# Routing logits summed by head during attention, sticky scan on two partitions, ranks in one accumulation

**Profile.** The page is one execution under the profiler, slowest core; times in us unless marked ns, Lnnn a source line. Parts: engine busy times, 40 slices in busy tenths (PEclk is TensorE's granted clock), DMA queues, the critical chain, the costliest instruction groups (busy, mean ns, idle before and its releaser), DMA issues. The chain is left out here.

```text
span 746.2 us, 10437 instructions
## 1 busy us (share of the span) xinstructions
PE 650.7 (87%) x3742; PEld 517.4 (69%) x3743; DVE 412.6 (55%) x705; ACT 352.0 (47%) x530; POOL 306.6 (41%) x192
## 2 busy tenths in 40 slices
PE   3999999999999887119899999999387899699998
PEld 1666666666666487019889999899265678588886
DVE  6677767876776323405346554561378876622222
ACT  4777777777777532005335553351346455522100
POOL 5471552734600055335156644560355655733200
PEclk9999999999999965558999999999788999989999
DMA  9106154162460083146477556700442102122311
GB/s 296 58 0 220 22 198 150 70 219 75 145 246 1 1 310 141 71 154 210 156 258 239 197 209 220 260 30 31 160 164 71 56 1 85 43 85 85 112 43 56
DMA packets 50975, 96.09 MB, mean 129 GB/s; under 512 B 16624, under 2 KB 16624, under 8 KB 50928
## 3 DMA queue, kind: packets, MB, share of 16 engines
q1 hardware_dynamic: 48720, 88.38, 34.5%
q0 software_dynamic: 1920, 6.29, 2.4%
q10 hardware_dynamic: 288, 0.79, 0.3%
HBM read 69.23 MB, written 26.21 MB: 128 GB/s over the span
## 5 line engine op out<-in xcount | busy, mean ns | idle before, releaser
L862 POOL TENSOR_TENSOR w_lo<-stage,w_hi 128x1024 fp32r<-128x1024 f32 x28 | 84.7, 3041 | 90.2 <-ACT w_hi L857 90.1
L299 DVE TENSOR_REDUCE scores<-scores 128x1 f32<-128x768 f32 x96 | 92.6, 965 | 42.9 <-PE scores L394 41.9
L240 ACT COPY probs_t<-turned 128x768 f32<-128x768 f32 x96 | 76.6, 798 | 58.1 <-PE turned L403 57.7
L248 ACT ACTIVATE probs<-scores,bias,scale 128x768 f32<-128x768 f32 x96 | 95.3, 993 | 12.7 <-DVE bias L306 12.3
L403 PE MATMUL turned<-ident,probs 128*128 128x128 f32 x576 | 80.7, 277 | 5.7 <-ACT probs_t L240 5.7
L403 PEld LDWEIGHTS turned<-ident,probs 128*128 128x128 f32 x576 | 67.1, 142 | 17.5 <-issue 15.2
L951 PE MATMUL up<-xt_hi,w_lo 128*128 128x256 f32 x256 | 74.5, 291 | 2.3 <-issue 2.3
L951 PE MATMUL up<-xt_hi,w_hi 128*128 128x256 f32 x256 | 74.4, 291 | 2.0 <-DVE xt_lo L904 2.0
L951 PE MATMUL up<-xt_lo,w_hi 128*128 128x256 f32 x256 | 74.2, 290 | 0.0
L415 PE MATMUL pv<-probs_t,v_in 128*64 128x384 f32 x384 | 72.3, 498 | 0.9 <-ACT probs_t L240 0.9
L394 PE MATMUL scores<-k_aug,q_aug 76*128 76x384 f32 x192 | 60.1, 395 | 7.4 <-DVE k_aug L292 4.9
(11 more groups left out here) (164 smaller groups left out, 1344.8 us busy)
## 6 DMA issues: line engine op xcount, KB each, us to landing
stage<-in_w SPq DMA_DIRECT2D x64, 512.0 KB, 4.6
wt_raw<-in_w_tok SPq DMA_DIRECT2D x12, 768.0 KB, 4.4
x_slots<-zeros SPq DMA_DIRECT2D x7, 1024.0 KB, 9.0
y_slots<-zeros SPq DMA_DIRECT2D x7, 1024.0 KB, 11.2
q_raw<-in_qT SPq DMA_DIRECT2D x16, 384.0 KB, 5.3
k_raw<-in_kT SPq DMA_DIRECT2D x14, 384.0 KB, 6.0
x_in<-x_slots SPq DMA_DIRECT2D x10, 512.0 KB, 5.0
y_slots<-y_out SPq DMA_DIRECT2D x8, 512.0 KB, 2.8
```

What stands on the lines that cost most here:

```text
L240: nc.scalar.copy(probs_t[j % 2][:, a, :, t % 3 * P:(t % 3 + 1) * P].rearrange("k (b n) q -> k b n q", b=2), turned[:, :, 0:HALF].rearrange ...
L248: nc.scalar.activation(probs[g % 3][:].rearrange("p (b n) -> p b n", b=2), scores[g % 2][:, :, 0:HALF], ACT.Exp, bias=bias[:, pair, a, t:t ...
L299: nc.vector.tensor_reduce(neg_max[g % 2], scores[g % 2][:, :, 0:HALF], AX.XY, ALU.max, negate=True).then_inc(s_neg, 1)
L862: name.tensor_tensor(w_lo[w][:, r, :], stage[:, r, :], w_hi[w][:, r, :].bitcast(F32), ALU.subtract).then_inc(done, 1)
```

**Old kernel.**

| | before |
|---|---|
| time, median of 3 runs | 745.25 us |
| lowest to highest | 743.82 to 746.28 us |
| time of the profiled execution | 747.97 us |
| its span | 746.2 us |
| TensorE busy | 650.7 us (87%) |
| VectorE busy | 412.6 us (55%) |
| ScalarE busy | 352.0 us (47%) |
| GpSimd busy | 306.6 us (41%) |
| mean granted TensorE clock | 0.931 of full speed |

**Reference program.**

```python
x = np.ascontiguousarray(attn_out.transpose(0, 2, 1, 3)).reshape(B, S, H * D)
...
logits = np.einsum('bsd,de->bse', x, w_gate)
local_gate = 1.0 / (1.0 + np.exp(-np.einsum('bsd,de->bse', x, w_local).squeeze(-1)))
out = np.zeros((B, S, D), dtype=np.float32)
for b in range(B):
    prev_e = -1
    for s in range(S):
        fresh_e = int(np.argmax(logits[b, s]))
        if s == 0 or local_gate[b, s] < 0.5:
            e = fresh_e
        else:
            e = prev_e if prev_e >= 0 else fresh_e
        prev_e = e
        ls = logits[b, s] - logits[b, s].max()
        p = np.exp(ls)
        p /= p.sum() + 1e-09
        h = np.maximum(x[b, s] @ w1[e], 0.0)
        out[b, s] = p[e] * (h @ w2[e])
```

**Modification.** The matrix products with the gate weights move into attention: `w_heads` holds, for each head of a pair, the gate weights with zeros for the other head, so that `out_t` times `w_heads` gives the unscaled logits of each head; VectorE scales them into `parts`, and a sum over the heads replaces the second turning of x. The constants of routing are written by GpSimd at the start of attention. The rows of sticky flags and of fresh experts lie on two partitions, one for each batch, instead of end to end on one. The rank comes from two products accumulated in one bank, and the units of each expert from comparisons. GpSimd no longer splits weights in routing: VectorE splits all 8 pieces of expert 0 after the gate values, ScalarE makes their high parts after its two routing steps, and of expert 1 only 4 pieces are loaded in routing and the other 4 at the start of the experts. The diff is cut to its core; removed lines that the listing above shows are mostly left out.

```diff
@@ -40,7 +45,63 @@
...
+class Route:
+    def __init__(self, nc, ctx):
+        def sb(name, shape, dt=F32):
+            return ctx.enter_context(nc.sbuf_tensor(name, shape, dt, side="right"))
+        self.w_route = sb("w_route", [P, NPAIRS // B, E + 1])
+        self.w_heads = sb("w_heads", [P, NPAIRS // B, 2, E + 1])
+        self.parts = sb("parts", [P, NC, E + 1, H])
+        self.logits = sb("logits", [P, NC, E + 1])
+        self.iota = sb("iota", [P, E], I32)
+        self.e_rev = sb("e_rev", [P, E])
+        self.limits = sb("limits", [P, E, NC // 2])
+        self.units = sb("units", [P, E + 1])
+        self.ones_e = sb("ones_e", [P, E])
+        self.resets = sb("resets", [P, E, NC])
+        self.ident_b = sb("ident_b", [P, P], BF16)
+        self.not_before = sb("not_before", [P, P], BF16)
+        self.ones_b = sb("ones_b", [P, P], BF16)
+def routing_constants(nc, pool, route, ident, s_w, s_route):
+    n_done = [0]
+    def done(ins):
+        n_done[0] += 1
+        ins.then_inc(s_route, 1)
+    done(nc.gpsimd.memset(route.w_heads[:], 0.0))
+    done(nc.gpsimd.iota(route.iota[:], pattern=[[1, E]], base=0, channel_multiplier=0))
+    done(nc.gpsimd.memset(route.not_before[:], 0.0))
+    done(nc.gpsimd.memset(route.resets[:], 1.0))
+    pool.wait_ge(s_route, 4)
+    done(nc.gpsimd.tensor_scalar(route.e_rev[:], route.iota[:], -1.0, float(E), ALU.mult, ALU.add))
+    done(nc.gpsimd.affine_select(out=route.not_before[:], in_=route.not_before[:], compare_op=ALU.is_gt, fill=-1.0, base=0,
+                                 pattern=[[1, P]], channel_multiplier=-1))
+    done(nc.gpsimd.memset(route.resets[:, :, 0:1], 0.0))
+    done(nc.gpsimd.memset(route.ones_b[:], 1.0))
+    done(nc.gpsimd.memset(route.ones_e[:], 1.0))
+    done(nc.gpsimd.memset(route.units[:, 0:1], 0.0))
+    for n in range(NC // 2):
+        done(nc.gpsimd.memset(route.limits[:, :, n], float(UNIT * n) if n > 0 else -1.0))
+    done(nc.gpsimd.tensor_copy(route.ident_b[:], ident[:]))
+    pool.wait_ge(s_w, 32)
+    for a in range(2):
+        rows = slice(a * D, a * D + D)
+        pool.wait_ge(s_route, n_done[0])
+        done(nc.gpsimd.tensor_copy(route.w_heads[rows, :, a, :], route.w_route[rows, :, :]))
+    assert n_done[0] == ROUTE_CONSTANTS
+    pool.wait_ge(s_route, ROUTE_CONSTANTS)
...
@@ -77,6 +138,8 @@
     turned = ctx.enter_context(nc.psum_tensor("turned", [P, 2, 512], F32))
     pv = ctx.enter_context(nc.psum_tensor("pv", [P, 512], F32))
     side = ctx.enter_context(nc.psum_tensor("side", [P, 512], F32))
+    head_logits = side[:, HALF:HALF + 3 * 2 * (E + 1)]
     s_const_ld = sem("s_const_ld")
     s_const = sem("s_const")
@@ -206,6 +271,7 @@
...
         pool.wait_ge(s_khi, 2)
+        routing_constants(nc, pool, route, ident, s_w, s_route)
...
@@ -328,6 +394,23 @@
             nc.vector.tensor_tensor(x_of(pair, tiles), side[:, 0:HALF].rearrange("q (t a d) -> q t a d", t=3, a=2),
                                     recip[:, :, tiles].rearrange("q a t -> q t a").unsqueeze(3).to_broadcast([P, 3, 2, D]),
                                     ALU.mult).then_inc(s_norm, 1)
+        def normalise_logits(j):
+            pair, half = divmod(j, 2)
+            dve.wait_ge(s_ot, j + 1)
+            dve.wait_ge(s_rec, 2 * pair + 2)
+            tiles = slice(3 * half, 3 * half + 3)
+            c = pair // 4 * T + 3 * half
+            h = pair % 4 * 2
+            nc.vector.tensor_tensor(route.parts[:, c:c + 3, :, h:h + 2].rearrange("q t e a -> q t a e"),
+                                    head_logits.rearrange("q (t a e) -> q t a e", t=3, a=2),
+                                    recip[:, :, tiles].rearrange("q a t -> q t a").unsqueeze(3).to_broadcast([P, 3, 2, E + 1]),
+                                    ALU.mult).then_inc(s_norm, 1)
+        def first_logits():
+            dve.wait_ge(s_norm, 2 * PARTS_OF_PAIRS // 2)
+            nc.vector.tensor_reduce(route.logits[:, 0:T, :], route.parts[:, 0:T, :, :], AX.X, ALU.add).then_inc(s_some, 1)
         dve.wait_ge(s_qk[0][0], 32)
         nc.vector.tensor_copy(k_aug[0][0][0:D, :], k_raw[0][0][0:D, :]).then_inc(s_kaug, 1)
@@ -354,7 +437,10 @@
             if n == 2 and 0 < pair <= NPAIRS:
                 reciprocals(pair - 1)
             if g >= NORM_LAG and (g - NORM_LAG) % 6 == 0 and (g - NORM_LAG) // 6 < PARTS_OF_PAIRS:
+                normalise_logits((g - NORM_LAG) // 6)
                 normalise((g - NORM_LAG) // 6)
+                if (g - NORM_LAG) // 6 == PARTS_OF_PAIRS // 2:
+                    first_logits()
     @block.tensor
     def _(pe):
@@ -375,7 +461,7 @@
...
             j = max(0, (g - TURN_LAG + 5) // 6)
             if j > 0:
-                pe.wait_ge(s_norm, j)
+                pe.wait_ge(s_norm, 2 * j)
         def score(g):
             pair, a, t = place(g)
@@ -419,6 +505,11 @@
         def turn_out(j):
             pe.wait_ge(s_oev, j + 1)
+            if j == 0:
+                pe.wait_ge(s_route, ROUTE_CONSTANTS)
+            for n in range(3):
+                nc.tensor.matmul(head_logits[:, n * 2 * (E + 1):(n + 1) * 2 * (E + 1)], out_t[j % 2][:, n * P:(n + 1) * P],
+                                 route.w_heads[:, j // 2 % 4, :, :].rearrange("p a e -> p (a e)"), start=True, stop=True)
             for n in range(3):
                 last = nc.tensor.transpose(side[:, n * P:(n + 1) * P], out_t[j % 2][:, n * P:(n + 1) * P], ident[:])
             last.then_inc(s_ot, 1)
@@ -519,60 +609,40 @@
...
+    banks = ps("banks", [P, 6, 512])
+    rows = [banks[0:B, 2 * n:2 * n + 2, :].rearrange("b k c -> b (k c)")[:, 0:S] for n in range(2)]
+    experts_ps = banks[:, 4, 0:NC]
+    rank_ps = banks[:, 5, 0:E * NC]
+    count_ps = banks[:, 4, NC:NC + E]
+    s_keep = sem("r_keep")
     s_ch = sem("r_ch")
+    s_fresh = sem("r_fresh")
     s_rows = sem("r_rows")
     s_srow = sem("r_srow")
     s_scan = sem("r_scan")
     s_cols = sem("r_cols")
     s_hot = sem("r_hot")
+    s_upto = sem("r_upto")
     s_cnt = sem("r_cnt")
     s_pos = sem("r_pos")
     s_dif = sem("r_dif")
@@ -582,28 +652,21 @@
     @block.sync
     def _(sp):
         for r in range(NP):
             load_piece(sp, w1, w2, stage, s_st, 0, r)
-        for r in range(NP):
+        for r in range(EARLY_PIECES):
             sp.wait_ge((s_wlv, s_wlp)[r % 2], r // 2 + 1)
             load_piece(sp, w1, w2, stage, s_st, 1, r)
         sp.wait_ge(s_sc, 16 * NC)
     @block.gpsimd
     def _(pool):
-        nc.gpsimd.iota(iota_i[:], pattern=[[1, E]], base=0, channel_multiplier=0).then_inc(s_cp, 1)
-        nc.gpsimd.memset(before[:], 1.0).then_inc(s_cp, 1)
-        nc.gpsimd.memset(ones_b[:], 1.0).then_inc(s_cp, 1)
-        pool.wait_ge(s_cp, 2)
-        nc.gpsimd.affine_select(out=before[:], in_=before[:], compare_op=ALU.is_gt, fill=0.0, base=0,
-                                pattern=[[1, P]], channel_multiplier=-1).then_inc(s_cp, 1)
-        for r in range(NP):
-            pool.wait_ge(s_wh, r + 1)
-            nc.gpsimd.tensor_tensor(w_lo[0][:, r, :], stage[:, r, :], w_hi[0][:, r, :].bitcast(F32),
-                                    ALU.subtract).then_inc((s_wlv, s_wlp)[r % 2], 1)
+        pool.wait_ge(s_ch, 1)
+        nc.gpsimd.tensor_scalar(keep[:, 0, :], logits[:, :, E], STICKY, None, ALU.is_ge).then_inc(s_keep, 1)
+        pool.wait_ge(s_keep, 1)
+        nc.gpsimd.memset(keep[0:1, 0, 0:NC:T], 0.0).then_inc(s_keep, 1)
+        pool.wait_ge(s_keep, 2)
+        nc.gpsimd.tensor_scalar(new[:], keep[:, 0, :], -1.0, 1.0, ALU.mult, ALU.add).then_inc(s_keep, 1)
         pool.wait_ge(s_clear, 2 * 16 * (NHEADS // 2))
         pool.wait_ge(s_pos, 1)
         for c in range(NC):
@@ -614,22 +677,13 @@
     @block.scalar
     def _(act):
-        def piece_high(r):
+        act.wait_ge(s_rows, 1)
+        nc.scalar.copy(keep_row[:], rows[0]).then_inc(s_srow, 1)
+        act.wait_ge(s_dif, 1)
+        nc.scalar.activation(expo[:], expo[:], ACT.Exp).then_inc(s_exp, 1)
+        for r in range(NP):
             act.wait_ge(s_st[r], 16)
             nc.scalar.copy(w_hi[0][:, r, :], stage[:, r, :]).then_inc(s_wh, 1)
-        for c in range(0, NC, 2):
-            act.wait_ge(s_tp, c + 1)
-            if c >= 2:
-                act.wait_ge(s_lg, c - 1)
-            nc.scalar.copy(x_t[0][:], x_tp[0]).then_inc(s_ev_a, 1)
-            piece_high(c // 2)
-        for r in range(NC // 2, NP):
-            piece_high(r)
-        act.wait_ge(s_rows, 1)
-        nc.scalar.copy(sticky_row, rows[:, 0, :, :].rearrange("a b n -> a (b n)")).then_inc(s_srow, 1)
-        act.wait_ge(s_dif, 1)
-        nc.scalar.activation(expo[:], is_top[:], ACT.Exp).then_inc(s_exp, 1)
     @block.vector
     def _(dve):
@@ -641,69 +695,45 @@
             ins.then_inc(s_ch, 1)
             dve.wait_ge(s_ch, n_chain[0])
...
+        def of_tiles(ap):
+            return ap.unsqueeze(1).to_broadcast([P, NC, E])
+        link(nc.vector.tensor_reduce(logits[:, T:NC, :], route.parts[:, T:NC, :, :], AX.X, ALU.add))
```

(153 more changed lines are left out.)

12 lines of the change are left out of this document (removed).

**Effect.** Faster: a run takes 3.7% less time than it did.

The kernel takes 717.04 us (median of 4 runs, 716.12 to 718.9) against 744.88 us (4 runs): a ratio of 0.9629 with a 95% interval of 0.961 to 0.9649, faster. The profiled execution took 716.68 us, its span is 714.9 us. The profiled execution of before (747.97 us) lay 3 us above its median, so the spans differ by 31.3 us where the medians differ by 27.8.

What follows compares the result with a forecast made beforehand. Routing was taken as a serial stretch of 47.2 us and attention as bound by TensorE. Sum: 745.25 - 35.5 (routing) + 6 (products in attention) + 1.25 (slower stores) = 717 us, range 709 to 727 us.

Steps and rivals of the forecast that it cites:

- the large term: Routing, last scaling to first store: 47.2 us falls to 11 to 12 us, saving 35 to 36 us.
- The main cause: Routing: a serial stretch of 47.2 us that every later stage waits for; the second turning with its products goes.
- the fourth stretch: Experts' first product to the end: no term of its own in the sum; pieces left for later should cost nothing.
- The chain to the first store: Routing after the change: head sum, short steps, products, scan of about 1.7 us, onehot, counting, slots; 11 to 12 us.
- A slow comparison: Routing: a 2.43 us comparison in a run of quarter-microsecond steps, counted among what the change removes.
- The products in attention: Attention, on TensorE, the limiting engine: 48 added products of 18 columns at 0.13 us each, 6 us in all.
- The stretch after the first store: First store to experts' first product, 25.1 us: chain stays; stores may slow by 1 to 2 us.
- two suspects: Routing's stores: early loads of expert 1 and VectorE's work may slow them by 1 to 2 us.
- these pieces: Pieces of expert 1 left for later loading: should cost nothing.
- Each low part: VectorE beside the stores: eight low parts, 1.9 us each at most, 15.2 us, fitting before the experts begin.

Runs made afterwards that it cites:

- old chain: Changed kernel with routing's constants, keep and fresh steps, one row of 1,536, prefix and totals, units and ranks as in the kernel before; 730.98 us.

**Why the prediction came out right, and which of its terms did not.**

The forecast was 717 us and the kernel takes 717.04. The direction and the large term held. That the sum met its number to the microsecond was luck: misses of opposite sign cancelled.

**The main cause held.** The forecast saw routing as a serial stretch and took the second turning of x, with its products, to be what the change removes. Shown: with the turning and its products alone put back in routing the kernel took 741.1 us, 24.1 us more. There TensorE was busy 28.08 of 29 us at a granted clock of 0.55 between attention and the logits (before: 28.32 of 29.56 us at 0.55), and the stores need the slots that are worked out from these logits. That this stretch is gone is the main cause of the gain.

**It needs the other parts.** With the logits moved alone the kernel took 738.0 us, a gain of 8.1 of 28 us: ScalarE's high parts of expert 0 held the sticky row until 284.4 us, and the long chain behind it let the first store start at 297.4 us; GpSimd split until 293.1. With only the split given back to GpSimd it took 727.6 us; with only the old chain 731.0 us, of which 7.5 us are the chain. The undone parts cost 24.1, 10.5 and 13.9 us, more together than the 28 us gained, because each part counts in full only once the others are off the path. Another part of the excess is not routing at all: 3.4 us of the 24.1 and 6.7 of the 13.9 lie behind the experts' first product (the fourth stretch, below).

**The chain to the first store was estimated too long.** Forecast 11 to 12 us, saving 35 to 36; measured 9.4, saving 37.7. The short steps overlapped more than assumed: TensorE turns the sticky row while VectorE still works out the fresh experts, ScalarE copies it while TensorE turns the fresh row, and the scan of 1.74 us starts 2.96 us after the sum over heads starts.

**A slow comparison was taken to be removed, and it only became fast.** The forecast counted the comparison of the logits with their maximum (2.43 us before) among the steps that go. It is still there and takes 0.26 us:

```profile
271.17 0.26 DVE L704 TENSOR_TENSOR is_top<-logits,top 128x96 f32<-128x96 f32 x1
```

Before, it ran beside GpSimd's split. With the logits moved alone it ran ahead of that split and took 0.26 us too, with all else of the old chain in place. So it was a cost of GpSimd's split, and not of the step.

**The products in attention were priced on a misread row.** The forecast took the eight matrix instructions of a row before (1.06 us) for eight products; they are four, since every such f32 product runs as two instructions. So its 0.13 us is the price of an instruction. By that price 96 of them are 12.7 us, not 6. The cost came out near the forecast, 7.1 us, for two reasons that it did not have. In attention a set of three products took 0.59 us up to the next instruction, and not 0.80. And the period of six steps grew from 14.97 to 15.45 us, 0.48 us: the score products behind the set hold TensorE for 0.35 us in place of 0.46, from their start to that of the next row:

```profile
162.60 0.52 PE L394 MATMUL scores<-k_lh,q_hl 128*128 128x384 f32 x2
163.06 0.85 PE L403 MATMUL turned<-ident,probs 128*128 128x128 f32 x6
```

```profile
166.02 0.52 PE L480 MATMUL scores<-k_lh,q_hl 128*128 128x384 f32 x2
166.37 0.82 PE L489 MATMUL turned<-ident,probs 128*128 128x128 f32 x6
```

The first two rows are of before, the others of after. The profile counts this slack as busy time: the idle time of TensorE did not change (2.81 us in ten periods before, 2.82 after). What the slack was is not known. With the products issued twice the 0.35 us stayed, the period grew by the whole of the second set, about 0.67 us, and attention took 11.5 us more.

**The stretch after the first store was mis-sized.** From the first store to the experts' first product the forecast had 1 to 2 us more; measured 3.9. It named two suspects, early loads of expert 1 and VectorE's split. The split did it: with none of expert 1's pieces loaded early the stores were as slow and the time 717.6 us; with GpSimd splitting ahead of the stores, every store after the first took 0.96 us. 3.2 us are the stores. The other 0.7 us lie between the last store and the first product, 11.7 us against 11.0, where the late pieces load beside the first tokens; the forecast had these pieces at nothing. The five other kernels with late pieces have 11.6 to 11.7 us there, and the one with only the logits moved, which loads all pieces early, 11.1; by itself this was not tested. Each low part took 1.15 us (forecast: 1.9 at most), and so the split was over at 288.8 us, long before the last store.

**A fourth stretch was left out.** The rest of the program was to cost nothing, and it is 4.7 us shorter in the traces. About 4 us of it, by estimate, are a pause of TensorE in the experts that the trace of after does not have: 2.3 us of standing still and about 3 us at half the clock behind it, which cost half of that. It may come and go: the profiled execution of before was 3 us slower than its median, so in the medians this term may be nearer 1 to 2 us. Why TensorE pauses there stays open.

**What to carry to other kernels.**

In a serial stretch between two stages, work that can be folded into the stage before costs its instructions there and saves its whole latency here, at half the clock; but look first at what else waits in that stretch (weights to split, copies in the same engine's queue), since the gain comes only when that moves too. Look, too, at what a slow step ran beside before it is counted as removed. Count instructions and not calls when a row is used as a price. A total that comes out right does not confirm its terms: cut both traces at the same events and compare term by term.

**What the runs showed of the hardware.**

**Indirect stores and VectorE.** GpSimd's indirect store takes 0.96 us of its engine alone and up to 1.97 us beside VectorE's subtraction of two SBUF operands: three stores in each of the five traces looked at in which VectorE splits beside the stores, with or without early loads of expert 1, and none in the three in which GpSimd splits ahead of them. The other way round, beside GpSimd's split VectorE's product of two SBUF operands took 2.07 us in place of 0.26 and its short cast 1.84 us in place of 0.17, while a step that read PSUM (0.21 us) and a reduction (0.33 us) kept their time. The Trainium skill, "SBUF — State Buffer", section "Who interferes with whom", tells of a port pair that the two engines share and lock for a whole instruction, which two SBUF operands of a `tensor_tensor` take against GpSimd's reads and a reduction does not; this agrees with the product, the reduction and the step that read PSUM. Why the cast, with its one operand, waited too, no run here tells. The same section infers that such a `tensor_tensor` leaves the writing of descriptors alone; here the stores slowed, so the measurement decides, though whether it is the reading of `pos` or the descriptors that waits was not told apart.

**A pause of TensorE in the experts.** Waits of TensorE in the experts, where nothing that the profile shows was waited for; of before, and then of the kernel with the logits moved alone (columns: what waited, for what, us in total, times, longest):

```profile
PE up L951 <- issue: 2.3, 1, 2.3
```

```profile
PE up L1008 <- issue: 4.0, 1, 4.0
```

| kernel | pauses, us | first product to the end, us |
|---|---|---|
| changed; GpSimd splits; no early loads | 0; 0; 0 | 406.8; 407.7; 407.0 |
| turning put back | 1.2 | 410.2 |
| before | 2.3 | 411.5 |
| old chain | 3.5 | 413.5 |
| logits moved alone | 4.0 | 412.8 |
| products twice | 6.7 | 418.0 |

The three kernels without a pause have the same program for TensorE; of the five with another program four have one, and the one with the products issued twice has two. Behind the pause the clock falls, as windows of before show:

```profile
362.00:363.00 1.00, 0.00 (x0) 0.00 (x0) 0.00 (x0) 0.00 (x0) 0.00 (x0) 1.00 0.33 119
...
365.00:366.00 1.00, 1.00 (x7) 1.00 (x6) 0.00 (x0) 0.00 (x0) 0.00 (x0) 0.50 0.08 16
366.00:367.00 1.00, 1.00 (x7) 1.00 (x6) 0.00 (x0) 0.00 (x0) 0.00 (x0) 0.50 0.00 0
```

In that gap the DMA queues of before moved the experts' output and two packets of instructions (queues of the stretch 360.9 to 364.3 us: packets, MB, share):

```profile
q1 hardware_dynamic: 282, 0.54, 42.2%
q8 instruction: 1, 0.02, 1.7%
q14 instruction: 1, 0.01, 0.6%
```

That TensorE waits there for its next instructions is likely, and was not tested: no run moved the program's position alone. The Trainium skill, "Runtime: NRT & Kernel Launch", section "Instruction fetch mechanics", says that each engine's instructions come in blocks of 16 KiB over a DMA queue of its own, mostly hidden; the packet of 0.02 MB in the gap fits that size. A packet alone makes no pause: the pages of before and after both count 30 of them. What it costs is by the table 0 to 6.7 us of pause, and as these are single traces, how often it occurs in a kernel's executions stays open.
